# Earlier split of the second layer's first output weight block, another buffer for its last block, and the closing stores on two queues

**Trace summary.** The page is one execution under the profiler, slowest core; times in us unless marked ns, Lnnn a source line. Parts: engine busy times, 40 slices in busy tenths (PEclk is TensorE's granted clock), DMA queues, the critical chain, the costliest instruction groups (busy, mean ns, idle before and its releaser), DMA issues.

```text
span 503.6 us, 9124 instructions
## 1 busy us (share of the span) xinstructions
PE 482.7 (96%) x3161; PEld 463.4 (92%) x3161; DVE 317.4 (63%) x643; ACT 212.7 (42%) x508; POOL 233.9 (46%) x250
## 2 busy tenths in 40 slices
PE   5998989999999999999999999999999999998996
PEld 3887978998999999998999999999899999988996
DVE  7585897657787474449678556438779622236663
ACT  1441536245635324236545423234654422245552
POOL 3540748535657326143746334340855522225673
PEclk9998999999999999999999999999999999999999
DMA  6768332123434680003344390002342320004562
GB/s 112 163 135 176 105 103 75 44 59 98 119 85 116 113 119 2 2 0 74 121 96 91 115 167 1 1 2 56 93 117 81 90 66 0 1 5 114 135 126 97
DMA packets 80729, 41.23 MB, mean 82 GB/s; under 512 B 51548, under 2 KB 80684, under 8 KB 80684
## 3 DMA queue, kind: packets, MB, share of 16 engines
q1 hardware_dynamic: 80684, 40.65, 36.2%
HBM read 38.67 MB, written 1.97 MB: 81 GB/s over the span
## 4 chain that ended last, share of the span: by engine, by line
PE 78%; DVE 12%; issue 3%; POOL 3%; ACT 3%; ACTq 0%; POOLq 0%; DVEq 0%
PE bank L976 38%; PE bank L984 16%; PE bank L987 8%; PE bank L940 4%; PE bank L928 3%; PE bank L904 2%; PE bank L881 2%; PE bank L935 2%; POOL w L837 1%; DVE u L750 1%; PE bank L946 1%; DVE xn L711 1%; PE bank L918 1%; PE bank L919 1%; DVE win L720 1%
## 5 line engine op out<-in xcount | busy, mean ns | idle before, releaser
L845 POOL TENSOR_TENSOR hidT<-hid,hidT 128x384 fp32r<-128x384 f32 x112 | 118.3, 1057 | 227.7 <-ACT hidT L510 227.4
L510 ACT CAST hidT<-hid 128x384 fp32r<-128x384 f32 x112 | 57.5, 513 | 131.5 <-DVE hid L733 93.8
L976 PE MATMUL bank<-x2T,win 128*128 128x384 f32 x512 | 100.2, 339 | 1.2 <-ACT x2T L551 0.8
L976 PEld LDWEIGHTS bank<-x2T,win 128*128 128x128 f32 x512 | 87.6, 188 | 2.9 <-DVE win L720 1.3
L727 DVE SCALAR_TENSOR_TENSOR u<-th,bank 128x384 f32<-128x384 f32 x48 | 26.6, 554 | 92.0 <-ACT th L532 91.9
L976 PE MATMUL bank<-xT,wg 128*128 128x384 f32 x384 | 76.4, 342 | 1.8 <-DVE u L727 1.8
L976 PE MATMUL bank<-xT,wv 128*128 128x384 f32 x384 | 76.3, 341 | 0.0
L984 PE MATMUL bank<-w,hidT 128*128 128x320 f32 x384 | 68.2, 313 | 4.1 <-POOL w L837 3.5
L976 PEld LDWEIGHTS bank<-xT,wg 128*128 128x128 f32 x384 | 67.1, 191 | 2.9 <-issue 2.0
L976 PEld LDWEIGHTS bank<-xT,wv 128*128 128x128 f32 x384 | 66.7, 189 | 1.2 <-DVE hid L733 0.4
L984 PEld LDWEIGHTS bank<-w,hidT 128*128 128x128 f32 x384 | 59.2, 188 | 6.9 <-POOL w L837 5.7
(11 more groups left out here) (126 smaller groups left out, 631.4 us busy)
## 6 DMA issues: line engine op xcount, KB each, us to landing
shared<-in_moe_w_out SPq DMA_DIRECT2D x38, 320.0 KB, 4.9
shared<-in_moe_w_in SPq DMA_DIRECT2D x34, 256.0 KB
shared<-in_moe_w_in SPq DMA_DIRECT2D x34, 128.0 KB
q_in<-in_q SPq DMA_DIRECT2D x12, 160.0 KB, 4.4
k_in<-in_k SPq DMA_DIRECT2D x12, 160.0 KB, 4.8
v_in<-in_v SPq DMA_DIRECT2D x12, 160.0 KB, 4.8
o_in<-in_o_gate SPq DMA_DIRECT2D x12, 160.0 KB, 4.4
shared<-in_moe_w_gate SPq DMA_DIRECT2D x6, 256.0 KB
```

The lines of the kernel that those rows point to most:

```text
L510: a.copy(hidT[:, i % NH, 0], hid[:, i % 2]).then_inc(s_hid_hi, 1)
L845: gp.tensor_tensor(hidT[:, i % NH, 1], hid[:, i % 2], hidT[:, i % NH, 0].bitcast(F32), ALU.subtract).then_inc(s_hid_lo, 1)
L976: last = te.matmul(dst, w[:, blk, col:col + P], x[:, part, xb, :], start=(n == 0), stop=(n == len(terms) - 1))
```

**Old kernel.**

| | us |
|---|---|
| median of 3 runs | 504.02 |
| lowest, highest | 503.9, 505.62 |
| the profiled execution, own time | 505.44 |
| its span (first to last instruction and DMA) | 503.6 |

**Task.**

```
x  = attention(q, k, v, i_gate, f_gate, o_gate)          # 1536 x 320
xn = x / sqrt(mean(x*x) + 1e-6) * rms_g
x  = (silu(xn @ w_gate) * (xn @ w_val)) @ w_out           # 320 -> 1536 -> 320
h  = x @ w_in                                             # 320 -> 2048
g  = max(h, 0) + alpha * min(h, 0)
y  = g @ w_out2                                           # 2048 -> 320
```

**Patch.** Three edits. (1) `split_w2(t, 0)` moves from `in 1` to the end of the item `val 11`, on ACT and on POOL. (2) Block 15 of `w_out2` is no longer put in `w2[:, 1]` but in the lo halves of the two `win` buffers (hi part in buffer 0, lo part in buffer 1). Its ACT copy then waits for the end of `in 14` and no longer for `out2 13`, and the code for it stands in the item `in 15`. (3) In the last `accumulate` of the last tile the lo matmuls of groups 0 and 1 come before all matmuls of group 2, and the store of group 2 is issued by ACT after its own copy, while SP issues the other two.

```diff
+        def w2_at(j, part):
+            if j == J2 - 1:
+                return win[:, part, XB:2 * XB].rearrange("p a n -> p (a n)")[:, 0:DM]
+            return w2[:, j % 2, part]
...
-            for g in range(G):
+            for g in range(G - 1):
                 if g == 1:
                     sp.wait_ge(s_y_dve, BACK + NT)
                 else:
-                    sp.wait_ge(s_y_act, BACK + 2 * NT - 1 + g // 2)
+                    sp.wait_ge(s_y_act, BACK + 2 * NT - 1)
                 sp.dma_start(out[(NT - 1) * TW + g * CH:(NT - 1) * TW + (g + 1) * CH, :], tok[:, g, 0:DM]).then_inc(s_y_out, 16)
...
# ScalarE, split_w2
-                act.wait_ge(s_out_mm, BACK + JA * t + (J1 + j - 1 if j >= 2 else j - 1))
-                a.copy(w2[:, p, 0], w2_raw[:, pair, p]).then_inc(s_w2_hi, 1)
+                if j == J2 - 1:
+                    act.wait_ge(s_in_mm, BACK + J2 * t + J2 - 1)
+                else:
+                    act.wait_ge(s_out_mm, BACK + JA * t + (J1 + j - 1 if j >= 2 else j - 1))
+                a.copy(w2_at(j, 0), w2_raw[:, pair, p]).then_inc(s_w2_hi, 1)
...
# ScalarE, mlp: at "val"
                     if j == J1 - 1:
                         split_win(t, 0)
                         split_win(t, 1)
+                        split_w2(t, 0)
...
                 elif what == "in":
-                    if j:
+                    if j > 1:
                         split_w2(t, j - 1)
                     if j < J2 - 2:
                         split_win(t, j + 2)
                     round_hidden(t, J1 + j)
-                elif what == "out2" and j == J2 - 3:
-                    split_w2(t, J2 - 1)
+                    if j == J2 - 1:
+                        split_w2(t, J2 - 1)
...
                     a.copy(tok[:, 2, 0:DM], ACC[2][:, 0:DM]).then_inc(s_y_act, 1)
+                    if t == NT - 1:
+                        act.wait_ge(s_y_act, BACK + 2 * NT)
+                        act.dma_start(out[t * TW + 2 * CH:(t + 1) * TW, :], tok[:, 2, 0:DM]).then_inc(s_y_out, 16)
...
# VectorE, mlp: at "in" (taken out of "out2" 13, where it read and wrote w2[:, 1])
+                    elif j == J2 - 1:
+                        dve.wait_ge(s_w2_lo, BACK + J2 * t + J2 - 1)
+                        dve.wait_ge(s_w2_hi, BACK + J2 * t + J2)
+                        vec.tensor_tensor(w2_at(j, 1), w2_raw[:, j // 2 % 2, j % 2], w2_at(j, 0).bitcast(F32), ALU.subtract).then_inc(s_w2_lo, 1)
# GpSimd, mlp
-                if what == "in" and j:
+                if what == "in" and j > 1:
                     split_w2(t, j - 1)
...
+                if what == "val" and j == J1 - 1:
+                    split_w2(t, 0)
...
# TensorE, accumulate
+                ends = t == NT - 1 and i == JA - 1
                 pe.wait_ge(s_hid_hi, BACK + JA * t + i + 1)
                 for g in range(G):
+                    if ends and g == G - 1:
+                        pe.wait_ge(s_hid_lo, BACK + JA * t + i + 1)
+                        for done in range(G - 1):
+                            te.matmul(ACC[done][:, 0:DM], hidT[:, i % NH, 1, done * CH:(done + 1) * CH], w_hi, start=False, stop=True).then_inc(s_acc_mm, 1)
                     for m, w in enumerate((w_hi, w_lo)):
                         te.matmul(ACC[g][:, 0:DM], hidT[:, i % NH, 0, g * CH:(g + 1) * CH], w, start=(first and m == 0), stop=False)
                 pe.wait_ge(s_hid_lo, BACK + JA * t + i + 1)
-                for g in range(G):
+                for g in range(G - 1 if ends else 0, G):
```

More of the change, by code:

```diff
@@ L1034, in mlp @@
                     pe.wait_ge(s_w2_lo, BACK + J2 * t + j + 1)
-                    accumulate(t, J1 + j, w2[:, j % 2, 0], w2[:, j % 2, 1], j == 0, j == J2 - 1)
+                    accumulate(t, J1 + j, w2_at(j, 0), w2_at(j, 1), j == 0, j == J2 - 1)
             def weights(n):
```

**Effect.**

| | before | changed | forecast |
|---|---|---|---|
| median, us | 504.45 (4 runs) | 499.52 (4 runs) | 500.0 (499.2 to 502.1) |
| lowest, us | 503.90 | 499.51 | |
| profiled execution, its time and span | 505.44, 503.6 | 499.65, 497.9 | |

A forecast was written before the change was run, and what follows sets the result against it. TensorE, busy 96% of the span, was taken to bound the kernel. The terms -3.8 + 0.1 + 0 - 0.35 = -4.05 us took the median of 504.02 to 500.0 us, range 499.2 to 502.1.

The forecast's parts named there:

- What bounds the kernel: Whole span: TensorE is busy 96% of 503.6 us, so only its waits and the program's two ends can matter.
- Edit 1, what it gives: At `out2 0` in each tile: TensorE's stall for GpSimd's `split_w2` goes, 0.95 us each, 3.8 us in four.
- The idle figure of 0.71: TensorE's listed wait at `out2 0`, in us, said to understate the stall of 0.95 us.
- What is late next: At `out2 1`: block 1's subtraction should be in time, so no wait; 0.4 us kept as the price.
- Rivals 2 and 4: Wait moves to `out2 1`, 501.6 us, chance 0.07; or nothing gained at `out2 0`, only the end's 0.3, 503.8 us, 0.05.
- rival 3: Block 0's load lands late in tile 0, holding ScalarE and TensorE: 506.5 us at 18.3 us from issue, chance 0.04.
- Edit 1, what it costs: ScalarE's moved copy delays tile 3's `x2` by 0.1 us; hidden in tiles 0 to 2, GpSimd's half costing nothing.
- The meeting with L711: Tiles 0 to 2: GpSimd's moved subtraction starts 10 to 30 ns behind VectorE's scaled attention output, which keeps 0.54 us.
- The price of the other outcome: GpSimd goes ahead of VectorE's scaled attention output in tiles 0 to 2: about 0.7 us each, 502.1 us, chance 0.20.
- Edit 2: Block 15 at tile 3's last `out2`: worth nothing, ScalarE's queue holds its copy; upper bound 0.6 us.
- Edit 3: End of program: first store starts 0.3 us sooner, up to 0.15 from gaps; 0.35 us taken, data setting the end.
- The base: Starting time: median 504.02 us, 1.4 below the profiled execution of 505.44; a saving applies to either alike.

The follow-up runs named there:

- the repeat: The changed kernel with all three edits, unaltered, run again beside the kernel with block 15 early on one chip: lowest 499.39 us.
- the memset's run: Changed kernel plus a tiny unread VectorE memset before the attention's scaled output of group 0, tiles 0 to 2: lowest 501.99 us, ratio to before 0.9972.
- the kernel with block 15 early: Changed kernel with ScalarE's copy of block 15 ahead of the rounding of hidden block 15 in `in 15`: lowest 499.50 us, 498.50 when run again.

**Why the prediction was right, step by step.**

- **What bounds the kernel.** Right: where I laid the timelines of the runs side by side, every gain or loss of 0.2 us or more from 100 us on lies at a wait of TensorE or of its weight loads, or behind the last matmul.
- **Edit 1, what it gives.** The mechanism was right and a little undersized: 0.95 us a tile forecast, 1.0 measured, 4.0 us in all by edit 1 alone. The idle figure of 0.71 would have given 2.8.
- **What is late next.** Nothing, as forecast. Block 1 had 0.9 us to spare in tile 0. Rivals 2 and 4 are excluded by the list of waits, which has none at `out2 0` and none at `out2 1`, rival 3 by the copy of block 0 running without idle time ahead of it.
- **Edit 1, what it costs.** In tile 3 0.1 us, as forecast. The meeting with L711 went as the added start times said, 30 ns in VectorE's favour, in all three tiles of the changed kernel's first trace. The price of the other outcome, 0.7 us a tile, was right too: 0.7 in tile 1 of the repeat, and 2.1 of the 2.5 us of the memset's run in three. What the step had wrong is the certainty. I took the order of the recorded starts to decide, from one row 10 ns behind; VectorE was 25 to 35 ns ahead both where it won and where it lost. The forecast holds for 25 of 27 meetings. That the changed kernel's first trace has all three on the good side was likely and not certain.
- **The rule of the page "SBUF — State Buffer"** of the Trainium skill, section "SBUF: two separate sides", that the loser is blocked and doesn't share, was borne out: L711's twin took 0.54 us where it won or met nobody, and otherwise 1.24 behind GpSimd's job of 0.86 or 1.3 behind that of 1.01, with nothing between. The price is a little below the other's full length, though: VectorE grew by 0.70 and 0.78 us, GpSimd by 0.37 behind 0.54. That the one which starts first gets the port can't be read off starts that are recorded 30 ns apart.
- **Edit 2.** Worth nothing, as forecast, and for the stated reason: ScalarE's queue, not the buffer, held block 15. The bound kept for it, 0.6 us, was too low: freed from the queue, block 15 gains 0.9, since again the gap in the weight loads (0.88) counts and not the idle figure.
- **Edit 3.** 0.35 us forecast, 0.29 from the order of the matmuls by the traces, and nothing that they show from the second queue. The limit was the data, as the DMA rows had it. The page "DMA: Bandwidth & Descriptors" of the Trainium skill, section "Issuing engines are not separate DMA queues", says that several issuing engines save only the time of issuing; the 3.3 us with one queue as with two agree.
- **The base.** I wrote that the profiled execution was 1.4 us above the median and that a saving applies to either alike. That was right, and the reason is now seen: 1.5 us of half clock in its opening. The traces past the opening are 4.3 us apart where 4.05 was forecast: 0.2 more from the four stalls' size and 0.2 more from `x2` in tile 2, less 0.15 for the late load and 0.1 at the end. The median lies 0.5 us under the forecast, and that the rest is so small is luck in part: the base was a median of three, 504.02, which a fourth execution moved to 504.45, and the kernel with the change had 499.52 in four executions and 501.01 in six later ones. Lowest against lowest, which depends least on the clumps, it is 4.4.

**What to carry to other kernels.**

A stall of TensorE is measured from weight load to matmul across it, against an unstalled pair of the same kind; the idle figure beside a matmul understated it by a quarter to a third here. When a job moves to an engine's idle time, look at which instruction of the neighbour it will meet there: of a VectorE and a GpSimd instruction with two SBUF operands each, the later one here grew by most of the other's length (0.70 us behind 0.86). If it matters who goes first, a semaphore between them, which cost 0.6 to 0.7 us more of idle GpSimd here and TensorE nothing, takes the chance away. An earlier semaphore brings nothing while the instruction that waits for it stands behind another one; move both.

**What the runs showed of the hardware.**

A memset of 0.06 us on VectorE cost 0.7 us, by letting GpSimd have the shared port first. With VectorE's recorded start 25 to 35 ns ahead the port went to VectorE in 25 meetings of 27 and to GpSimd in two. TensorE's clock fell to 1.2 GHz for some 3.4 us, from about 45 us on, in one execution of the kernel with block 15 early and not in another; its busy share from 44 to 45 us was 0.57 in the first and 0.62 in the second. It fell in the traced execution of before as well, after 0.59, and did not in that of the changed kernel, after 0.56. What decides between them stays open.
